# Gather order, single transposes and two plain float32 chunks of w2 in the expert blocks

**Trace summary.** One profiled execution on the slowest core, in us unless ns is written; L12 is line 12 of the kernel. 1 busy time (PEld: TensorE's weight loads), 2 busy tenths in 40 slices (PEclk: granted clock), 3 DMA queues, 4 the chain that ended last, 5 costly groups with the idle time before them and its releaser, 6 DMA issues.

```text
span 517.4 us, 8988 instructions
## 1 busy us (share of the span) xinstructions
PE 467.4 (90%) x2735; PEld 403.6 (78%) x2739; DVE 383.6 (74%) x612; ACT 310.9 (60%) x516; POOL 93.0 (18%) x87
## 2 busy tenths in 40 slices
PE   7999999996869999987899992969999998999992
PEld 3999999996547888876788881548887887888882
DVE  7777677875758888865687861668998897889970
ACT  1331233332147888875788860069898887998970
POOL 4000000000021233221323420012131211221220
PEclk8765666775779999999999997879999999999997
DMA  8488668841644110666310001666777667101000
GB/s 286 94 241 256 201 165 244 236 150 50 240 153 139 39 38 20 207 226 235 141 46 31 27 31 25 236 213 229 258 264 235 227 242 265 36 15 44 25 15 4
DMA packets 38498, 75.40 MB, mean 146 GB/s; under 512 B 7076, under 2 KB 26622, under 8 KB 38480
## 3 DMA queue, kind: packets, MB, share of 16 engines
q1 hardware_dynamic: 32832, 65.58, 40.0%
q0 software_dynamic: 4096, 9.55, 5.4%
q10 hardware_dynamic: 1552, 0.05, 0.2%
HBM read 70.02 MB, written 8.31 MB: 151 GB/s over the span
## 4 chain that ended last, share of the span: by engine, by line
PE 61%; DMA 21%; DVE 7%; issue 6%; ACT 1%; DVEq 1%; ACTq 1%; SPq 0%; POOLq 0%; POOL 0%
PE bank L780 13%; PE bank L746 11%; DMA xrow<-x_rows,gidx 9%; PE bank L785 7%; PE bank L662 6%; PE bank L757 5%; DMA x_rows<-yrow,sidx 4%; PE bank L764 4%; PE bank L667 4%; DMA out_dram<-yrow,sidx 4%; PE bank L624 2%; PE bank L649 2%; PE bank L644 2%; DMA w1s<-in_moe_w_dram 2%; PE bank L719 1%
## 5 line engine op out<-in xcount | busy, mean ns | idle before, releaser
L1100 DVE TENSOR_TENSOR w_parts<-w1s,w_parts 128x1536 fp32r<-128x1536 f32 x60 | 105.3, 1757 | 28.0 <-ACT w_parts L528 26.9
L1108 DVE TENSOR_TENSOR w_parts<-w2s,w_parts 128x768 fp32r<-128x768 f32 x120 | 107.6, 953 | 4.2 <-ACT w_parts L535 4.2
L746 PE MATMUL bank<-w_parts,xT_hi 128*128 128x512 f32 x360 | 99.6, 407 | 2.8 <-ACT xT_hi L542 2.8
L528 ACT ACTIVATE w_parts<-w1s 128x1536 fp32r x60 | 88.7, 1481 | 22.1 <-SPq L327 13.2
L535 ACT ACTIVATE w_parts<-w2s 128x768 fp32r x120 | 94.6, 837 | 5.0 <-PE bank L785 3.1
L780 PE MATMUL bank<-w_parts,hT_hi 128*128 128x384 f32 x480 | 96.1, 341 | 0.5
L402 POOL DMA_INDIRECT xrow<-x_rows,gidx x34 | 44.4, 1305 | 280.7 <-DVE gidx L1090 154.4
L780 PEld LDWEIGHTS bank<-w_parts,hT_hi 128*128 128x128 f32 x480 | 82.5, 188 | 5.8 <-issue 5.8
L746 PEld LDWEIGHTS bank<-w_parts,xT_hi 128*128 128x128 f32 x360 | 68.7, 196 | 16.0 <-issue 2.5
L785 PE MATMUL bank<-w_parts,hT_lo 128*128 128x384 f32 x240 | 52.1, 338 | 2.4 <-DVE hT_lo L1145 2.2
L757 PE MATMUL bank<-w_parts,xT_lo 128*128 128x512 f32 x180 | 53.5, 406 | 0.0
(11 more groups left out here) (137 smaller groups left out, 511.9 us busy)
## 6 DMA issues: line engine op xcount, KB each, us to landing
w1s<-in_moe_w_dram SPq DMA_DIRECT2D x16, 1536.0 KB, 6.8
w2s<-in_moe_w_dram SPq DMA_DIRECT2D x16, 1536.0 KB, 7.4
rkt<-in_rk_dram SPq DMA_DIRECT2D x12, 288.0 KB
vt<-in_v_dram SPq DMA_DIRECT2D x8, 336.0 KB, 3.3
vT<-in_vT_dram SPq DMA_DIRECT2D x8, 288.0 KB, 9.5
x_rows<-out_pair SPq DMA_DIRECT2D x4, 576.0 KB, 4.3
wt<-in_w_dram SPq DMA_DIRECT2D x12, 146.4 KB
rkt<-in_rk_dram SPq DMA_DIRECT2D x2, 768.0 KB
```

The lines of the kernel that those rows point to most:

```text
L528: nc.scalar.activation(w1c[:, HI, :, cols], w1s[:, bass.ds(s, 1), :, cols].rearrange("p a k n -> p (a k) n"), ACT.Copy).then_inc(w1_hi[m], 1)
L746: nc.tensor.matmul(h_ps[f][:], xT[HI][:, q, :], w1c[:, z, q, cols], start=(q == 0 and z == HI), stop=False)
L1100: nc.vector.tensor_tensor(w1c[:, LO, :, cols], w1s[:, bass.ds(s, 1), :, cols].rearrange("p a k n -> p (a k) n"), w1c[:, HI, :, cols].bitca ...
L1108: nc.vector.tensor_tensor(w2c[:, LO, ks, :].rearrange("p k n -> p (k n)"), w2s[:, bass.ds(s, 1), ks, :].rearrange("p a k n -> p (a k n)"), ...
```

**Starting point.**

| | before |
|---|---|
| median of 3 runs | 519.75 us (519.33 to 521.03) |
| span of the profiled execution | 517.4 us |
| busy: TensorE, VectorE, ScalarE | 467.4, 383.6, 310.9 us |
| 378 to 505 us: TensorE, VectorE, ScalarE busy of 127 | 122.87, 108.50, 108.99 us |
| granted TensorE clock, 378 to 505 us | 1.00 |
| GpSimd before a gather, waiting for a scatter to land, 225 to 345 us | 26.1 us in 8 waits |
| longest steps of the chain between the layers | DMA w1s 8.29 us, DMA w2s 6.84 us |

**Task.**

```python
x = attention(r, k, v, w, u)              # 1536 tokens x 384, float32
for layer in (1, 2):                      # w1: 8 x 384 x 1024, w2: 8 x 1024 x 384
    e_idx = argmax(x @ w_gate (+ modality bias), axis=1)
    for e in range(8):
        mask = e_idx == e
        h = maximum(x[mask] @ w1[e], 0.0)
        out[mask] = gate_w[mask, None] * (h @ w2[e])
    x = out
```

**Change tried.** GpSimd now makes the gather and scatter indices itself and does not wait for a scatter before the next gather; in layer 1 it issues scatter b after the logits of block b, then gather b+3. The wait for a landed scatter stands before the next scatter. The transposes of h are placed one at a time behind matmuls 3 to 6 (counting from 0) of the second half of the first product, and of the second product. Of w2's eight chunks of 128 rows, six are split into HI and LO as before; the last two are multiplied as plain float32 out of the weight slot, with a plain float32 copy of h's transposes (hT_full), so TensorE reads a slot number from memory in each block, and a slot is refilled only after its last block has been multiplied. VectorE takes over the copy of the transposed result from ScalarE (layer 1), and ScalarE and VectorE have their pieces in another order. Shown are the constants, the waits, GpSimd's new part, and the new lines of ScalarE, TensorE and VectorE.

```diff
-    W2C = 4
-    KC = KF // W2C
+    W2C = 3
+    KC = 2
+    KN = KF - W2C * KC
...
+        full_ps = lg_ps[:, 512 - KN * P:512]
...
+        hT_full = sb("hT_full", [P, KN, P])
...
-                sp.wait_ge(w2_lo[mo], blocks * W2C)
+                sp.wait_ge(y_filled[mo], blocks)
...
+                def gather(column, n):
+                    nc.gpsimd.tensor_copy(gidx[:], column).then_inc(gidx_set[m], 1)
+                    pool.wait_ge(gidx_set[m], n + 1)
                     hold()
                     pool.indirect_dma_start(xrow[:, 0:wide], None, src[:, :],
                                             bass.IndirectOffsetOnAxis(ap=gidx[:, 0:1], axis=0),
                                             bounds_check=bound, oob_is_err=False).then_inc(x_in[m], 16)
 
-                def scatter(n):
-                    pool.wait_ge(sidx_ready[m], n)
+                def next_gather(b):
+                    pool.wait_ge(x_in[m], 16 * b + 32)
+                    pool.wait_ge(xt_filled[m], b + 2)
+                    gather(tok[:, bass.ds(b + 2, 1)], b + 2)
+                def scatter(b, first=False):
+                    if not first:
+                        pool.wait_ge(y_stored[m], 16 * b)
+                    nc.gpsimd.tensor_copy(sidx[:], tok[:, 0:1] if first else tok[:, bass.ds(b, 1)]
+                                          ).then_inc(sidx_set[m], 1)
+                    pool.wait_ge(sidx_set[m], b + 1)
                     if m == 0:
-                        pool.wait_ge(lg2_ready, n)
+                        pool.wait_ge(lg2_ready, b + 1)
                     else:
-                        pool.wait_ge(y_ready[m], n + 1)
+                        pool.wait_ge(y_ready[m], b + 2)
                     hold()
                     pool.indirect_dma_start(dst[:, :], bass.IndirectOffsetOnAxis(ap=sidx[:, 0:1], axis=0),
                                             yrow[:, 0:dst.shape[1]], None, bounds_check=bound,
                                             oob_is_err=False).then_inc(y_stored[m], 16)
-                    pool.wait_ge(y_stored[m], 16 * n)
-                    pool.sem_inc(y_freed[m], 1)
 
                 if m == 0:
                     pool.wait_ge(x_stored, 16 * (NG // 2))
-                pool.wait_ge(gidx_ready[m], 1)
-                gather()
-                pool.wait_ge(gidx_ready[m], 2)
+                pool.wait_ge(tok_ready[m], 1)
+                gather(tok[:, 0:1], 0)
+                pool.wait_ge(x_in[m], 16)
                 pool.wait_ge(xt_filled[m], 1)
-                gather()
-                late = 1 - m
-                if late:
-                    pool.wait_ge(gidx_ready[m], 3)
-                    pool.wait_ge(xt_filled[m], 2)
-                    gather()
-                with pool.Fori(late, blocks - 1) as b:
-                    if late:
+                gather(tok[:, 1:2], 1)
+                next_gather(0)
+                if m == 0:
+                    scatter(0, first=True)
+                    next_gather(1)
+                    with pool.Fori(1, last) as b:
                         scatter(b)
-                    pool.wait_ge(gidx_ready[m], b + 3)
-                    pool.wait_ge(xt_filled[m], b + 2)
-                    gather()
-                    if not late:
-                        scatter(b + 1)
-                if late:
-                    scatter(count)
+                        next_gather(b + 1)
+                    scatter(last)
+                else:
+                    scatter(0, first=True)
+                    with pool.Fori(1, count) as b:
+                        next_gather(b)
+                        scatter(b)
+                pool.wait_ge(y_stored[m], 16 * count)
...
+                def relu(b, f):
+                    act.wait_ge(h_filled[m], 2 * b + f + 1)
+                    nc.scalar.activation(h[:, f * FH:(f + 1) * FH], h_ps[f][:], ACT.Relu).then_inc(h_ready[m], 1)
+                def h_high(b, f):
+                    act.wait_ge(ht_filled[m], 2 * b + f + 1)
+                    ks = slice(4 * f, 4 if f == 0 else W2C * KC)
+                    cols = (ks.stop - ks.start) * P
+                    nc.scalar.activation(hT[HI][:, ks, :].rearrange("p k n -> p (k n)"), ht_ps[f][:, 0:cols],
+                                         ACT.Copy).then_inc(ht_hi[m], 1)
+                def block_of(b, more):
+                    s = slot_of(b)
+                    w2_high(s, 1)
+                    relu(b, 0)
+                    w2_high(s, 2)
+                    h_high(b, 0)
+                    relu(b, 1)
                     if more:
                         need, s = expert_of(b + 1)
-                    if tail:
-                        evac_yt(b)
-                    for f in range(2):
-                        act.wait_ge(h_filled[m], 2 * b + f + 1)
-                        nc.scalar.activation(h[:, f * FH:(f + 1) * FH], h_ps[f][:], ACT.Relu).then_inc(h_ready[m], 1)
-                        if f == 0 and more:
-                            act.wait_ge(experts_in, need)
-                            w1_high(s, 0)
-                    for f in range(2):
-                        act.wait_ge(ht_filled[m], 2 * b + f + 1)
-                        nc.scalar.activation(hT[HI][:, 4 * f:4 * f + 4, :].rearrange("p k n -> p (k n)"), ht_ps[f][:],
-                                             ACT.Copy).then_inc(ht_hi[m], 1)
+                        act.wait_ge(experts_in, need)
+                        w1_high(s, 0)
+                    h_high(b, 1)
+                    x_high(b + 2)
                     if more:
                         w1_high(s, 1)
-                    x_high(b + 2)
-                    if more:
 
                         act.wait_ge(y_half[m], b + 1)
-                        w2_high(s, range(W2C // 2))
-                    act.wait_ge(y_filled[m], b + 1)
-                    act.wait_ge(y_freed[m], b + 1)
+                        w2_high(s, 0)
+                    act.wait_ge(y_filled[m], b + 2)
+                    act.wait_ge(sidx_set[m], b + 1)
...
+                def h_transpose(b, k):
+                    f, q = divmod(k, 4)
+                    if q == 0:
+                        pe.wait_ge(h_ready[m], 2 * b + f + 1)
+                    if k < W2C * KC:
+                        dst = ht_ps[f][:, q * P:(q + 1) * P]
+                    else:
+                        dst = full_ps[:, (k - W2C * KC) * P:(k - W2C * KC + 1) * P]
+                    ins = nc.tensor.transpose(dst, h[:, k * P:(k + 1) * P], ident[:])
+                    if k in (3, W2C * KC - 1):
+                        ins.then_inc(ht_filled[m], 1)
+                    if k == KF - 1:
+                        ins.then_inc(full_filled[m], 1)
+                def first_product(b, f, between):
+                    cols = slice(f * FH, (f + 1) * FH)
+                    pe.wait_ge(w1_lo[m], 2 * b + f + 1)
+                    n = 0
+                    for q in range(KD):
+                        for z in (HI, LO):
+                            nc.tensor.matmul(h_ps[f][:], xT[HI][:, q, :], w1c[:, z, q, cols],
+                                             start=(q == 0 and z == HI), stop=False)
+                            between(n)
+                            n += 1
+                    if f == 0:
+                        pe.wait_ge(xt_ready[m], b + 1)
+                    for q in range(KD):
+                        ins = nc.tensor.matmul(h_ps[f][:], xT[LO][:, q, :], w1c[:, HI, q, cols],
+                                               start=False, stop=(q == KD - 1))
+                        if q == KD - 1:
+                            ins.then_inc(h_filled[m], 1)
+                        between(n)
+                        n += 1
                 def block_of(b, tail):
 
+                    def in_first(n):
+                        if tail and n == 5:
+                            results_t(b)
+                    def in_second(n):
+                        if tail and n == 1:
+                            logits_2(b)
+                        if 3 <= n <= 6:
+                            h_transpose(b, n - 3)
                     pe.wait_ge(x_hi[m], b + 1)
+                    first_product(b, 0, in_first)
+                    s = pe.value_load(ctl[m][0:1, SLOT, bass.ds(b, 1)], min_val=0, max_val=NSLOT - 1)
+                    first_product(b, 1, in_second)
+                    pe.wait_ge(x_in[m], 16 * b + 32)
+                    x_transposes()
 
                     pe.wait_ge(y_ready[m], b + 1)
+                    if tail:
+                        pe.wait_ge(lg2_ready, b)
+                    pe.wait_ge(ht_hi[m], 2 * b + 1)
+                    for q in range(4):
+                        if q % KC == 0:
+                            pe.wait_ge(w2_lo[m], W2C * b + q // KC + 1)
+                        for z in (HI, LO):
+                            nc.tensor.matmul(y_ps[:, 0:DM], hT[HI][:, q, :], w2c[:, z, q, :],
```

(147 more changed lines are left out.)

12 lines of the change are left out of this document (removed).

**Estimate beforehand.** The prediction took TensorE to bound both expert layers, except where gathers come late. It summed 519.75 - 8.5 (gathers) - 1.5 (layer starts) + 10 (plain chunks) - 12 (transposes) to about 508 us, range 499 to 517 us.

**After the run.** Change in run time: +2.2%.

| | before | changed |
|---|---|---|
| median of 4 runs | 519.59 us (519.33 to 521.03) | 533.94 us (526.76 to 535.51) |
| ratio to before | | 1.022 (95% interval 1.015 to 1.029) |
| span of the profiled execution | 517.4 us | 532.7 us |
| layer 1, from the first copy of y to the last (13 blocks) | 150.12 us | 154.28 us |
| layer 2, the same (15 blocks) | 152.95 us | 166.23 us |

The kernel became slower, by about 2%; the interval does not say whether by more or less than 2%. Some executions run in a slower state at a lower granted clock: each ratio here, with its interval, uses the others alone, while medians and ranges take all. The lengths of the layers and blocks are read from the start of ScalarE's copy of y into yrow, once a block, in each kernel's timeline. The expert blocks took 17.4 us more (4.16 and 13.28), and the rest took 2.1 us less.

What follows compares the result with a forecast made beforehand.

Steps and rivals of the forecast that it cites:

- the relief of VectorE and ScalarE is off the path: Expert blocks of both layers: less work on VectorE and ScalarE was given no term in the sum of the forecast.
- Single transposes were to save 12 us: h's transposes, both layers: 155 ns batched, 110 ns between matmuls, 0.25 us idle gone; 0.4 us a block, 12 us.
- The two parts named for this step: Each block: transposes at 110 ns instead of 155 ns, and the 0.25 us idle ahead of the second product gone.
- Plain float32 chunks were to cost 10 us: w2's plain chunks: 690 ns each against 519 ns split, 0.35 us more in each of 30 blocks, 10 us.
- The gathers were to give back 8.5 us: Late gathers while weights stream in, 7.5 us in layer 1 and 2.9 us in layer 2: 8.5 of 10.4 us back.
- The discount of 1.9 us: Late gathers of both layers: only 8.5 us of the 10.4 us lost was expected back.
- The 1.5 us at the starts of the layers: First block of each layer: ScalarE reaches its x parts one 0.84 us copy sooner, about 1.5 us saved.
- Plain chunks and single transposes as the main cause: Rival in the follow-ups, on TensorE's own work: with reads moved, blocks stay 10.8 us or more; no chance given.
- The case named for the slower side, 526 us: Transposes save nothing, plain chunks cost 10 us, scatter and gather still queue or TensorE waits for its slot number; slower 0.08.

**Why the prediction was wrong.**

**The main cause of the slower time is where two engines read their registers.** The change put ScalarE's reads of the next expert and slot (0.79 us) and VectorE's read of the slot (0.63 us) into a ring of waits: TensorE's first product, ScalarE's parts of h and of w1, VectorE's low parts, and TensorE's next first product. The ring took 11.05 us a block in layer 2, more than TensorE's own work. With only these reads moved, ScalarE's to where it stood idle for 0.71 us and VectorE's ahead of h's low parts, the blocks fell from 11.85 to 11.21 us in layer 1 and from 11.05 to 10.19 us in layer 2, and the two layers together by 21.7 us (8.4 and 13.3). On one chip the median was 514.75 us (513.10 to 516.29) with the reads moved, 537.87 us (526.94 to 539.46) without, and 519.86 us for the kernel before. The step "the relief of VectorE and ScalarE is off the path" is the one that failed: their busy time fell, by 16.8 and 31.8 us, but their order, with these reads in it, had become the path. What should have been followed is one tensor, the low part of w1's first half. Before, ScalarE copied the high part of that half, and VectorE made the low part, ahead of h's parts of the block, and both read their registers at the start of the block. Afterwards ScalarE's copy came behind the second Relu and h's first part, VectorE's low part behind all of h's, and each right behind a register read.

**Single transposes were to save 12 us and saved nothing.** This step failed as well, and without its 12 us the prediction's own sum is 519.75 us, outside its range, before any ring is counted. The prediction took 155 ns for a batched transpose, a mean of busy time, and hoped for 110 ns between matmuls. The chain gives 0.11 us to a single one, as hoped, but also 0.44 us to the first batch of four; the second batch, which starts behind a wait, took 0.58 us. So eight cost 1.02 us in batches and 0.88 us singly. The 0.25 us idle ahead of the second product, which was to go, stayed: its first four matmuls took 0.96 us with single transposes, where four behind other matmuls take 0.70 us. (The two parts named for this step, 8 x 45 ns and 0.25 us, add up to 0.61 us a block; 0.4 us was used, and no reason given.) With batches put back and the reads ahead of the first Relu, the blocks of layer 1 took the same 11.19 us; layer 2 stood at 10.17 us with batches and at 10.19 us with single ones and the reads in idle time.

**Plain float32 chunks were to cost 10 us and cost about 7.5 us.** Two chunks took 1.30 us, six fp32r matmuls of the same size 6 x 173 ns = 1.04 us: 0.26 us a block, 7.8 us in 30 blocks. The kernel with the reads in idle time took 7.5 us more in its layers than the one before with GpSimd's part alone (3.25 in layer 1, 4.25 in layer 2), and differs from it by plain chunks, single transposes and the engines' order, so this total is not the chunks' alone. The mechanism was right, and the size 0.09 us a block too large: four passes were put at 690 ns, and a chunk took 650. The Trainium skill, "FP8 and Floating Point Precision", section "TensorE Precision Notes", gives true float32 four passes through the array; the trace agrees in that 650 ns are 3.8 of the 173 ns of an fp32r matmul.

**The gathers were to give back 8.5 us and gave 11.8 us.** With GpSimd's part alone on the kernel before, layer 1 took 7.5 us less and layer 2 4.3 us less, and the time was 507.42 us beside 518.1 us. The waits of layer 2 had been read right, 2.9 us, but its three late blocks together took 4.3 us more than undisturbed ones. The discount of 1.9 us for a queue that puts scatter and gather in line was not needed.

**The 1.5 us at the starts of the layers are not shown.** They were put down to ScalarE, which reaches the first block's x parts sooner. Between the layers the changed kernel took 1.35 us less, but GpSimd's part alone, with ScalarE's order as before, took 1.56 us less there. The first copy of y came 0.6 us sooner, and in a second trace of the same changed kernel another 7.3 us sooner, so that figure says nothing.

Against the prediction's sum, the ring adds 21.7 us and the transposes' missing gain 12 us, while gathers, plain chunks and the stretches outside the layers take off 3.3, 2.5 and 0.6 us. That gives 535 us; the median was 533.94 us. The layers' terms are differences between traces that lead step by step from the kernel before to the changed one, so they must add up, and their sum is no further evidence.

**The rivals.** Plain chunks and single transposes as the main cause fell: with both kept and only the reads moved, the ratio to the kernel before was 0.990 (0.984 to 0.995). The case named for the slower side, 526 us, had the wrong engine: TensorE's own read of a slot number, new in each block, shows no gap (with the other reads moved, three matmuls end at 445.82 us, and the next begin at 445.83). The Trainium skill, "Advanced Engine Details and Errata", section "Engine Queue Depths", gives TensorE a queue of 64 instructions and ScalarE and VectorE one of 8. What the traces show is that TensorE, with matmuls ahead of it, hid its read, while ScalarE, whose next instruction needs the number that is read, stood for 0.79 us; no run here measured a queue's depth or shows that the depth is the reason.

Left open: how much of the 21.7 us each of the two engines' reads would give back alone, as they were only moved together; the 0.2 us a block for which the changed kernel's weight load also waits for w1's second half; and whether TensorE would work through all eight split chunks in less time with the reads where the engines are idle.

**What to carry to other kernels.**

When engines work one block ahead of each other, follow each tensor once round the ring, from the product that frees its buffer to the product that reads it, and add register loads as work of their engine: here 0.79 and 0.63 us of reads in the ring, once for each of 30 blocks, cost 21.7 us, and nothing that can be seen where ScalarE stood waiting and VectorE read ahead of h's low parts. A lower busy share of the helpers says nothing about the ring. Take the price of a piece from the steps of the chain, not from a mean of busy time, and try the parts of a change alone: GpSimd's part by itself made this kernel 2.2% faster (ratio 0.978, 0.970 to 0.986).

**What was not expected of the hardware.**

- Reading two numbers from memory into registers left ScalarE idle for 0.79 us, nearly as long as its copy of 128x768 elements (0.84 us), though part of the first read ran beside the Relu; reading one number left VectorE idle for 0.63 us. Both figures include the short steps around the reads; the slot's read on ScalarE is 0.28 and 0.15 us in the chain.
- A matmul sequence behind a wait took longer: six 512-column matmuls 1.65 us behind the 0.53 us wait, and 1.40 us without it, at the same granted clock of 1.00. Behind the wait the weight loads start with the matmuls, at 446.19 us; without it they start at 443.40 us, 0.34 us ahead of the matmuls' step in the chain.
- The time of one and the same kernel goes with the mean clock granted during the attention, the first 140 us: 0.67 in the first trace of the changed kernel and 0.76 in its second, where the first copy of y came at 154.25 us and not at 161.52 us, and the span was 525.2 us and not 532.7 us. The undisturbed blocks behind it agree to about 0.01 us (11.85 and 11.86, 11.05 and 11.06). Blocks and layers, not medians, carry the comparisons above.
